# Splitting W_out of layer 2 in every pair of tiles instead of storing its parts in DRAM

### Which function is being tuned?

```python
# attention over 4 x 8 heads, 768 steps, head size 48, then two MLP layers
x = attn_out.transpose(0, 2, 1, 3).reshape(3072, 384)
h = x @ moe_w_in                  # 384 x 2048
g = h / (1 + exp(-1.702 * h))
x = g @ moe_w_out                 # 2048 x 384
h = x @ moe2_w_in
g = h * tanh(log1p(exp(h)))       # Mish
out = g @ moe2_w_out
```

### What was edited?

Only 27 chunks are stored in DRAM in place of 43; W_out's 16 are no longer read, split and stored during layer 1. In every pair, the ring's load reads the raw 128x384 group of W_out into the second half of its place. ScalarE rounds it into the first half (`ring_high`), and VectorE subtracts that from the raw half in place (`ring_low`). TensorE waits for `ring_lo` instead of the load.

```diff
-CHUNKS = 5 * TRIPLES + 2 + NF
-CALM = QUIET + (12, 13, 14, 15)
+CHUNKS = 5 * TRIPLES + 2
+CALM = QUIET + (12, 14)
...
+        ring_raw = [lo_1_raw[:, (2 + e) * WIDE:(3 + e) * WIDE] for e in range(RING)]
...
+        def ring_through(q):
+
+            p, j = divmod(q, TRIPLES)
+            return min(NF * p + 3 * j + RING, NF * PAIRS - 1)
...
             def load_ring(m):
 
-                sp.dma_start(f32(ring[m % RING]), park[2 + 5 * TRIPLES + m % NF]).then_inc(ring_in[m % RING], 16)
+                k = m % NF
+                sp.dma_start(ring_raw[m % RING][:, DM:WIDE], wts_d[1, k - 1 if k else LEFT, :, 1, :]).then_inc(ring_in[m % RING], 16)
...
+            def ring_high(m):
+
+                act.wait_ge(ring_in[m % RING], 16 * (m // RING + 1))
+                act.activation(ring[m % RING][:, 0:DM], ring_raw[m % RING][:, DM:WIDE], ACT.Copy).then_inc(ring_hi, 1)
...
+                    if last and 11 <= s < 15:
+                        ring_high(s - 11)
...
                     for r in IN_TURN[6:10]:
                         factor_hi(p + 1, r)
+                for m in range((ring_through(q - 1) if q else 3) + 1, ring_through(q)):
+                    ring_high(m)
                 gate_x(q, 1, 5)
                 gate_y(q, 2, 5)
                 gate_x(q, 3, 6)
                 gate_x(q, 4, 7)
                 gate_x(q, 5, 8)
+                if ring_through(q) > (ring_through(q - 1) if q else 3):
+                    ring_high(ring_through(q))
...
+            def ring_low(m):
+
+                dve.wait_ge(ring_hi, m + 1)
+                to = ring[m % RING][:, DM:WIDE]
+                dve.tensor_tensor(to, ring_raw[m % RING][:, DM:WIDE], f32(ring[m % RING][:, 0:DM]), ALU.subtract).then_inc(ring_lo, 1)
...
+                    if last and 12 <= s < 16:
+                        ring_low(s - 12)
...
                     low(UNITS_OF * p + 1)
+                if q and ring_through(q - 1) > (ring_through(q - 2) if q > 1 else 3):
+                    ring_low(ring_through(q - 1))
                 dve.wait_ge(y_ready, y_count(p, j, 1))
...
                 low(unit_of(q, 0))
+                if p and j == 0:
+                    ring_low(ring_through(q - 1) + 1)
                 dve.wait_ge(x_ready, x_count(p, j, 5))
                 dve.wait_ge(y_read, y_count(p, j, 2))
                 rest_of(q, 1, x_sum, x_read)
...
                 low(unit_of(q, 3))
+                for m in range((ring_through(q - 1) if q else 3) + (2 if p and j == 0 else 1), ring_through(q)):
+                    ring_low(m)
                 dve.wait_ge(x_ready, x_count(p, j, 8))
                 dve.wait_ge(y_read, y_count(p, j, 3))
                 rest_of(q, 5, x_sum, x_read)
...
                 if m == 0:
-                    pe.wait_ge(ring_in[e], 16 * ((NF * p + k) // RING + 1))
+                    pe.wait_ge(ring_lo, NF * p + k + 1)
                     pe.wait_ge(g_done, count)
```

More of the change, by code:

```diff
@@ L109, in mlp_rwkv_program @@
         win_hi = sb("win_hi", [P, NF, KD, P], F32R)
+        lo_1_raw = raw_view("win_lo_raw", [P, NF * DM])
         win_lo = sb("win_lo", [P, NF, KD, P], F32R)
@@ L314, in mlp_rwkv_program @@
         t_sum = sem("t_sum")
+        ring_hi = sem("ring_hi")
+        ring_lo = sem("ring_lo")
         f_hi = sem("f_hi")
```

### Where does the old version spend its time?

The page is one execution under the profiler, slowest core; times in us unless marked ns, Lnnn a source line. Parts: engine busy times, 40 slices in busy tenths (PEclk is TensorE's granted clock), DMA queues, the critical chain, the costliest instruction groups (busy, mean ns, idle before and its releaser), DMA issues.

```text
span 830.1 us, 16220 instructions
## 1 busy us (share of the span) xinstructions
PE 821.5 (99%) x6343; PEld 685.4 (83%) x6343; DVE 379.9 (46%) x639; ACT 368.6 (44%) x677; POOL 316.6 (38%) x397
## 2 busy tenths in 40 slices
PE   7999999999999999999999999999999999999998
PEld 6999888888888888888888888888888888888886
DVE  7755344534544453451111244455444456544445
ACT  4644233343334334332543444566354466444543
POOL 5888537444553622220961410037800057100000
PEclk9999999999999999999999999999999999999999
DMA  9564435645654565541134053443464434344301
GB/s 264 177 214 125 119 121 156 179 156 156 188 167 143 151 194 169 172 132 52 38 115 171 19 178 128 152 150 115 144 220 152 144 126 173 129 153 146 140 20 76
DMA packets 65741, 118.77 MB, mean 143 GB/s; under 512 B 8161, under 2 KB 38242, under 8 KB 65666
## 3 DMA queue, kind: packets, MB, share of 16 engines
q1 hardware_dynamic: 65328, 117.62, 43.9%
q10 hardware_dynamic: 338, 0.12, 0.1%
HBM read 88.02 MB, written 21.63 MB: 132 GB/s over the span
## 4 chain that ended last, share of the span: by engine, by line
PE 98%; DVE 1%; DMA 0%; issue 0%; ACT 0%; POOL 0%; DVEq 0%; POOLq 0%
PE h L1836 24%; PE acc L1864 24%; PE h L1911 20%; PE acc L1986 12%; PE pair L1986 8%; PE a_bank L1986 4%; PE pair L1753 1%; PE pair L1724 1%; PE a_bank L1667 1%; PE a_bank L1766 1%; PE a_bank L1690 0%; PE pair L1667 0%; PE pair L1766 0%; PE h L1690 0%; PE acc L2001 0%; PE a_bank L1776 0%
## 5 line engine op out<-in xcount | busy, mean ns | idle before, releaser
L1836 PE MATMUL h<-xs,win_hi 128*128 128x512 f32 (+1 forms) x636 | 173.0, 374 | 0.0
L1509 DVE TENSOR_TENSOR g_lo<-h,g_hi 128x512 fp32r<-128x512 f32 (+1 forms) x106 | 67.9, 640 | 218.3 <-ACT g_hi L1129 218.3
L1572 DVE TENSOR_TENSOR xs_raw<-xs_raw,h 128x512 f32<-128x512 f32 x120 | 79.7, 685 | 133.9 <-PE h L1911 132.3
L1836 PEld LDWEIGHTS h<-xs,win_hi 128*128 128x128 f32 x636 | 112.8, 188 | 21.0
L1129 ACT ACTIVATE g_hi<-h 128x512 fp32r<-128x512 f32 (+1 forms) x106 | 59.2, 558 | 123.8 <-PE acc L1864 123.2
L1125 ACT ACTIVATE h<-h 128x512 f32<-128x512 f32 (+1 forms) x106 | 57.5, 543 | 96.1 <-PE h L1836 96.1
L850 POOL TENSOR_TENSOR arena<-arena 112x512 f32<-112x512 f32 x40 | 53.8, 1368 | 114.5 <-DMA arena<-in_rk 112.3
L1864 PE MATMUL acc<-g_hi,wout_lo 128*128 128x512 f32 (+1 forms) x318 | 84.8, 369 | 0.0
L1864 PE MATMUL acc<-g_lo,wout_hi 128*128 128x512 f32 (+1 forms) x318 | 84.8, 369 | 0.0
L1864 PE MATMUL acc<-g_hi,wout_hi 128*128 128x512 f32 (+1 forms) x318 | 84.8, 369 | 0.0
L1243 ACT ACTIVATE xs_raw<-h 128x512 f32<-128x512 f32 x82 | 49.0, 598 | 79.4 <-PE h L1911 77.0
(11 more groups left out here) (215 smaller groups left out, 1422.6 us busy)
## 6 DMA issues: line engine op xcount, KB each, us to landing
win_lo<-park SPq DMA_DIRECT2D x48, 384.0 KB, 3.2
park<-mid SPq DMA_DIRECT2D x43, 384.0 KB, 2.7
win_hi<-park SPq DMA_DIRECT2D x8, 1152.0 KB, 5.4
arena<-in_rk SPq DMA_DIRECT2D x46, 192.0 KB, 3.5
wout_hi<-park SPq DMA_DIRECT2D x7, 1152.0 KB, 5.3
mid<-in_wts SPq DMA_DIRECT2D x16, 384.0 KB, 6.7
win_hi<-park SPq DMA_DIRECT2D x8, 768.0 KB, 6.9
xs<-xt SPq DMA_DIRECT2D x118, 48.0 KB, 2.0
```

Of the source, the lines that this page charges most:

```text
L1509: dve.tensor_tensor(g_lo[:, g % 2, cols], h_cols(g), f32(g_hi[:, g % 2, cols]), ALU.subtract).then_inc(glo_done, 1)
L1572: dve.tensor_tensor(to, to, bank, op).then_inc(read, 1)
L1836: ins = pe.matmul(hb, w[:, f, kd, :], x_part(lo, par, kd)[:, c0:c1], start=i + kd == 0, stop=i == 2 and kd == KD - 1)
```

### What were the times without the change?

| | before |
|---|---|
| median of 3 runs | 832.03 us |
| profiled execution, its own time | 831.93 us |
| its span in the profile | 830.1 us |
| TensorE busy (PE) | 821.5 us, 99% |
| VectorE (DVE), ScalarE (ACT), GpSimd (POOL) busy | 379.9, 368.6, 316.6 us |
| chain that ended last | PE 98%, DVE 1% |
| DMA | 118.77 MB, 143 GB/s mean |
| reads of W_out's parts, win_lo<-park | 48, 384.0 KB each, 3.2 us to landing |

### Did it help?

Change in run time: +1.4%.

The changed kernel takes 843.66 us (843.22 to 844.49, 4 runs) against 832.0 us before: a ratio of 1.0138, with a 95% interval of 1.0126 to 1.015, or 11.7 us more. The profiled execution spans 841.9 us in place of 830.1. The range of 830.9 to 834.6 us does not hold it.

The account below looks back on a forecast made before the run. TensorE was taken to bound the kernel, so only new waits could add time: 0.2 to 0.6 us from one VectorE subtraction, met twice, on 832.0 us before. Forecast 832.4 us, range 830.9 to 834.6.

Parts of the forecast that it names:

- TensorE bounds the kernel and only new waits can cost time: Where pairs begin, 460 to 560 us, TensorE is busy 99.90 of 100 us; no matmul goes, so time grows or stays.
- the removed layer-1 work lies on no path: Layer 1: 16 roundings on ScalarE and 16 subtractions on VectorE removed, 8.3 and 12.4 us of work, none on the path.
- the gap of 1.15 us on ScalarE ahead of the second gate of a triple holds two roundings: Two roundings, 1.03 us, stand ahead of that gate; the tightest gap, behind the next pair's factors, is 1.15 us.
- the subtraction in the first triple of a pair costs TensorE 0.1 to 0.3 us each time: Pairs 2 and 3: a VectorE low part of about 0.55 us costs TensorE 0.1 us, at 778 ns 0.3 us.
- the gaps at the places of the new work decide whether it shows: ScalarE and VectorE in the pairs: added work mostly fits idle gaps or precedes late-needed work; only 0.2 to 0.6 us shows.
- contention beside GpSimd costs at most about 0.75 us at each of four places: Pair turns: 1.15 us gap fails, VectorE's low parts run longer beside GpSimd; 835.0 us; slower by over 0.2% had 0.16.

### Why was the prediction wrong?

The prediction gave 832.4 us, and the kernel took 843.66 us. By "turn" the passage from one pair of tiles to the next is meant.

- **That TensorE bounds the kernel and only new waits can cost time** was right. With one rounding and one subtraction per turn moved, the kernel with all the added work takes 832.27 us against 832.09 before: what was removed and what was added together cost nothing.
- **That the removed layer-1 work lies on no path** was right: the loss sits in the two turns between pairs, 5.76 and 5.77 us of 11.76, and the stretch ahead of them shows a lag of 0.22 us.
- **That the gap of 1.15 us on ScalarE ahead of the second gate of a triple holds two roundings** was right. With one other rounding and its subtraction moved away, both roundings still stand there, 0.31 us of the gap is left, and TensorE has no wait of 4 us.
- **That the subtraction in the first triple of a pair costs TensorE 0.1 to 0.3 us each time** was too high. It took 0.55 us, and the product behind it kept its distance to 0.01 us (602.55 us before, 608.54 after, with a lag of 5.98 already there).
- **That the gaps at the places of the new work decide whether it shows** is the step that failed. The prediction looked at each engine's own idle time and at who waits for it, and gave the rounding at the end of a pair's fourth triple no price. That rounding does fit its gap on ScalarE (0.51 us in 0.98), but the two roundings behind it release GpSimd, which starts 0.41 us later. GpSimd's subtractions for the next pair then meet VectorE's subtraction of two SBUF operands at another moment, and VectorE is kept out until GpSimd's run ends: 5.65 us in place of 1.22, a TensorE wait of 4.07 us, and then a granted clock of 0.50.
- **That contention beside GpSimd costs at most about 0.75 us at each of four places** (the slower end, 835.0 us) named the right neighbour and mis-sized it. The subtraction held up was not one of the added ones, and 0.75 us is about one GpSimd instruction; here it was held up by what was left of a run of eight, at 5.8 us a turn with the slower clock.

The main cause is thus GpSimd's unbroken run of subtractions for the next pair, which keeps a VectorE subtraction out at the two turns (5.65 us in place of 1.22 at the first). It is set off by a shift of GpSimd of under half a microsecond. Three runs show it. A copy of 0.51 us by ScalarE at that place in each turn, in the kernel before and without any of the change, takes 843.21 us. The changed kernel with a wait that lets VectorE go first takes 832.68 us. The changed kernel with the rounding and its subtraction moved out of GpSimd's way in the two turns takes 832.27 us. Putting the rounding behind those of the factors alone did not help (843.76 us): the subtraction, then later, went in between two subtractions of GpSimd, and GpSimd was late again. How the shift sets the loss off, by the moment at which VectorE asks or by a pause of GpSimd that is lost, stays open.

The Trainium skill, SBUF — State Buffer, section "Who interferes with whom", states that a VectorE instruction with two SBUF inputs contends with a GpSimd instruction that reads SBUF. Its section "Summary: rules for kernel authors" states that the second of the two to issue fully blocks until the first finishes. The traces agree that one is held up: 1.22 us in place of 0.69. On how long, the measurement differs: the wait was for what was left of eight GpSimd instructions of 0.75 us, not for one.

### What carries over to other kernels?

Where VectorE and GpSimd both work on operands in SBUF, a gap on the engine that gets the new instruction is not enough: follow whom it releases, and see whether that moves a run of GpSimd against a VectorE instruction that TensorE waits for. The price of such a meeting can be the length of what is left of GpSimd's unbroken run, not of one instruction, and here it was had by moving a third engine by 0.4 us. An order made explicit at that place (GpSimd waits for the VectorE instruction ahead of the critical one) took it away without moving any work of the other engines.

### What did the runs show of the hardware?

- A VectorE subtraction with two SBUF operands lasted 5.52 to 6.28 us in five kernels at the first turn, always until GpSimd's run had ended, and 0.69 to 1.22 us where it got in. Meanwhile ScalarE's copies kept their 0.51 to 0.62 us.
- What decides whether it gets in stays open. One reading is the moment within a GpSimd instruction (one starts every 0.70 us). Each factor is two instructions, and only ahead of the first the program has a wait. Asked behind a start of the first of two: in at 0.24 us, kept out at 0.36, 0.46, 0.51 and 0.60. Asked behind a start of the second: in at 0.07 and 0.40, kept out at 0.51. But beside the sums that GpSimd makes later, the same line got in at 0.49 us, after the change:

```profile
593.52 2.58 POOL L1018 TENSOR_TENSOR win_hi_raw<-mid 128x256 f32<-128x256 f32 x3 [0.26 <-POOL xt_late L1064]
594.01 0.80 DVE L1596 TENSOR_TENSOR xs<-xs_raw,g_lo 128x512 fp32r<-128x512 f32 x1 [1.38 <-ACT g_lo L1273]
```

- Another reading is how long GpSimd has run without a pause. In the pairs of all eight kernels, VectorE's subtractions that were kept out asked during the 15th to 17th instruction of an unbroken run, and those that got in during the fifth at the latest, counted from GpSimd's last pause or VectorE's last entry. In the kernel before, GpSimd paused for 0.10 us ahead of the run of six, at 568.36 us, until ScalarE had rounded the next factor (at 568.39 us); in the changed kernel, where GpSimd is later, the pause is gone. GpSimd ahead of the run, before and after:

```profile
566.90 1.46 POOL L1054 TENSOR_TENSOR arena_late<-mid,arena_late 128x256 fp32r<-128x256 f32 x2
```

```profile
567.59 1.45 POOL L1064 TENSOR_TENSOR arena_late<-mid,arena_late 128x256 fp32r<-128x256 f32 x2
```

- That reading does not hold by itself either: in layer 1 of the changed kernel, a VectorE subtraction that asked during the second instruction of a GpSimd run lasted 2.58 us, from 271.40 us, past the end of the GpSimd instruction after it (273.56 us). No run changed the moment and the pause apart from each other.
- After a wait of 4.07 us TensorE had 0.8 us at 2.4 GHz (granted clock 1.00) and then a stretch at 1.2 GHz (0.50 to about 580 us, 1.00 again behind it), which made a turn's price 5.8 us.
